# The first gate group in two halves, and low parts of the first weight moved into the end of the attention

## What was changed

Three things are moved or cut.

- The first gate group (two up tiles, 1024 columns) is worked on as two halves of 512 columns, each with a semaphore step of its own (`gate_first_inputs` on ScalarE, `gate_first_poly` on VectorE). Reciprocal and quotient of the group stay whole. Later groups are as before, with the numbers that they wait for shifted.
- Of the first weight's 16 low parts GpSimd makes 6 instead of 7. VectorE makes the next five inside the attention, behind its copy of the second last pair of blocks, and one behind the attention, where before all five of its early ones stood behind the attention. The last four stay between the gate groups.
- The last low part of the tokens of a batch (`attend_low(DONE_B0 - 1)`), which the first up tile waits for, is made ahead of VectorE's copy instead of behind it.

```diff
+    first_in = sem("first_in")
-    POOL_IN, SPLIT_FROM, SPLIT_EVERY = 7, 9, 6
+    POOL_IN, SPLIT_FROM, SPLIT_EVERY = 6, 9, 6
     LATE_IN = FT - 4
+    END_IN = LATE_IN - 1
@@ scalar
+        def gate_first_inputs(f):
+
+            src, cs = banks(f, 1), slice(f * CH, (f + 1) * CH)
+            act.wait_ge(hidden_ready, f + 1)
+            act.activation(quad[:, cs], src, ACT.Square).then_inc(first_in, 1)
+            act.activation(absh[0][:, cs], src, ACT.Abs, scale=coef_b[:, 0:1]).then_inc(first_in, 1)
+            act.activation(poly[:, cs], src, ACT.Identity, scale=coef_a[:, 3:4],
+                           bias=coef_a[:, 2:3]).then_inc(first_in, 1)
             attend_out(HEADS - 4)
-            gate_inputs(0)
+            gate_first_inputs(0)
             attend_out(HEADS - 1)
+            gate_first_inputs(1)
@@ vector, attend_pair
+            if n == HEADS - 4:
+                attend_low(DONE_B0 - 1)
             attend_copy(n)
+            if n == HEADS - 4:
+                for f in range(POOL_IN, END_IN):
+                    split_in_low(f)
...
-            for m_out in outs_at(n):
-                attend_low(m_out)
+            if n != HEADS - 4:
+                for m_out in outs_at(n):
+                    attend_low(m_out)
@@ vector
+        def gate_first_poly(f):
+
+            src, cs = banks(f, 1), slice(f * CH, (f + 1) * CH)
+            dve.wait_ge(first_in, 3 * f + 2)
+            dve.scalar_tensor_tensor(quad[:, cs], quad[:, cs], abs_b1, absh[0][:, cs], ALU.mult,
+                                     ALU.add).then_inc(quad_ready, 1)
+            dve.wait_ge(first_in, 3 * f + 3)
+            dve.tensor_tensor(poly[:, cs], poly[:, cs], src, ALU.mult).then_inc(poly_ready, 1)
+            dve.wait_ge(poly_ready, 2 * f + 1)
+            dve.scalar_tensor_tensor(poly[:, cs], poly[:, cs], coef_a[:, 1:2], src, ALU.add,
+                                     ALU.mult).then_inc(poly_ready, 1)
@@ vector, behind the attention
             attend_low(HEADS - 4)
-            for f in range(POOL_IN, LATE_IN):
+            for f in range(END_IN, LATE_IN):
                 split_in_low(f)
+            gate_first_poly(0)
             split_out_low(0)
-            gate_poly(0)
             attend_low(HEADS - 1)
+            gate_first_poly(1)
@@ tensor, up(n)
-                pe.wait_ge(poly_ready, 2 * (n // 2 - 2) + 2)
+                pe.wait_ge(poly_ready, 2 * (n // 2 - 2) + 4)
```

More of the change, by code:

```diff
@@ L513, in gate_inputs @@
             act.wait_ge(hidden_ready, 2 * g + 2)
-            if g >= 1:
-                act.wait_ge(product_ready, g)
+            act.wait_ge(product_ready, g)
             act.activation(quad[:], src, ACT.Square).then_inc(act_in_ready, 1)
@@ L519, in gate_inputs @@
             act.activation(absh[par][:], src, ACT.Abs, scale=coef_b[:, 0:1]).then_inc(act_in_ready, 1)
-            if g >= 1:
-                act.wait_ge(rest_ready, g)
+            act.wait_ge(rest_ready, g)
             act.activation(poly[:], src, ACT.Identity, scale=coef_a[:, 3:4],
@@ L525, in gate_reciprocal @@
         def gate_reciprocal(g):
-            act.wait_ge(quad_ready, g + 1)
+            act.wait_ge(quad_ready, g + 2)
             if g >= 1:
@@ L559, in _ @@
                                        banks(6, 1, P), ACT.Copy).then_inc(heads_hi, 1)
-            gate_inputs(0)
+            for f in range(2):
+                gate_first_inputs(f)
         def mid_high(c):
@@ L795, in gate_poly @@
             src = banks(2 * par, 2)
-            dve.wait_ge(act_in_ready, 3 * g + 2)
+            dve.wait_ge(act_in_ready, 3 * g - 1)
             dve.scalar_tensor_tensor(quad[:], quad[:], abs_b1, absh[par][:], ALU.mult, ALU.add).then_inc(quad_ready, 1)
-            dve.wait_ge(act_in_ready, 3 * g + 3)
+            dve.wait_ge(act_in_ready, 3 * g)
             dve.tensor_tensor(poly[:], poly[:], src, ALU.mult).then_inc(poly_ready, 1)
-            dve.wait_ge(poly_ready, 2 * g + 1)
+            dve.wait_ge(poly_ready, 2 * g + 3)
             dve.scalar_tensor_tensor(poly[:], poly[:], coef_a[:, 1:2], src, ALU.add, ALU.mult).then_inc(poly_ready, 1)
         def gate_quotient(g):
-            dve.wait_ge(poly_ready, 2 * g + 2)
+            dve.wait_ge(poly_ready, 2 * g + 4)
             dve.wait_ge(recq_ready, g + 1)
@@ L812, in gate_rest @@
             par = g % 2
-            dve.wait_ge(quad_ready, g + 1)
+            dve.wait_ge(quad_ready, g + 2)
             dve.wait_ge(gate_hi_ready, g + 1)
@@ L868, in _ @@
             split_out_low(0)
-            gate_poly(0)
+            for f in range(2):
+                gate_first_poly(f)
         def mid_low(c):
@@ L1137, in up_half @@
             if isinstance(t, int) and t < 2:
-                pe.wait_ge(poly_ready, 2 * (N_GROUPS - 2 + t) + 2)
+                pe.wait_ge(poly_ready, 2 * (N_GROUPS - 2 + t) + 4)
             if half == 0:
```

## The program it belongs to

```python
def _attn_ref(q, k, v, n_global, n_local):       # B=2, H=8, S=768, D=64
    scores = q @ k.T / sqrt(D) + bias            # bias = -slope * distance
    scores = where(keep, scores, -1e9)           # keep: first 8 keys, or the 96 before
    a = exp(scores - max); a = a / (sum(a) + 1e-9)
    return a @ v
def _moe_ref(x, w_in, w_out, a, b):              # 1536 tokens, 512 -> 2048 -> 512
    h = x @ w_in
    P = a[0] + a[1] * h + a[2] * h * h + a[3] * h * h * h
    Q = 1.0 + np.abs(b[0]) * np.abs(h) + np.abs(b[1]) * h * h
    return (P / (Q + 1e-6)) @ w_out
def _moe2_ref(x, w_in, w_out, g_ln):             # 512 -> 1024 -> 512
    h = x @ w_in
    solu = h * softmax(h)
    return (layernorm(solu) * g_ln) @ w_out
```

## The kernel as it stood

| | before |
|---|---|
| median of 3 runs, us | 487.05 (486.7 to 487.63) |
| profiled execution, us | 486.76 |
| its span, us | 484.8 |
| TensorE busy, us | 471.2 (97%) |
| VectorE busy, us | 376.6 (78%) |
| ScalarE busy, us | 257.2 (53%) |
| GpSimd busy, us | 65.4 (13%) |

### Profiler output for the unedited kernel

One profiled execution on the slowest core, in us unless ns is written; L12 is line 12 of the kernel. 1 busy time (PEld: TensorE's weight loads), 2 busy tenths in 40 slices (PEclk: granted clock), 3 DMA queues, 4 the chain that ended last, 5 costly groups with the idle time before them and its releaser, 6 DMA issues.

```text
span 484.8 us, 7570 instructions
## 1 busy us (share of the span) xinstructions
PE 471.2 (97%) x2736; PEld 383.7 (79%) x2736; DVE 376.6 (78%) x702; ACT 257.2 (53%) x462; POOL 65.4 (13%) x140
## 2 busy tenths in 40 slices
PE   6899989999999999999999999999999999999997
PEld 5677668777888878888888788888888888888885
DVE  5999985999999989887789999999785555555550
ACT  4999983455564654544555554453454343333341
POOL 3788882200000000000000000000000000000000
PEclk9999999999999999999999999999999999999999
DMA  8999977700000000000033445431012222222201
GB/s 304 360 312 407 407 300 270 254 0 1 0 1 1 0 1 0 1 0 0 1 87 88 144 116 159 110 115 51 1 43 67 65 65 65 65 65 70 76 28 43
DMA packets 26961, 50.25 MB, mean 104 GB/s; under 512 B 2224, under 2 KB 16560, under 8 KB 25392
## 3 DMA queue, kind: packets, MB, share of 16 engines
q1 hardware_dynamic: 23760, 37.23, 22.2%
q0 software_dynamic: 2880, 12.58, 7.9%
q10 hardware_dynamic: 288, 0.01, 0.0%
HBM read 40.38 MB, written 3.15 MB: 90 GB/s over the span
## 4 chain that ended last, share of the span: by engine, by line
PE 80%; DVE 9%; ACT 4%; DMA 2%; issue 2%; POOL 1%; SPq 0%; DVEq 0%; ACTq 0%; POOLq 0%
PE ps L1130 8%; PE ps L1132 8%; PE ps L1131 8%; PE ps L1061 7%; PE ps L1063 7%; PE ps L1062 7%; PE ps L1195 5%; PE ps L1193 5%; PE ps L1194 5%; PE ps L1150 4%; PE ps L1149 4%; PE ps L1148 4%; DMA k_sb<-in_k_win 2%; ACT probs L477 2%; PE ps L1176 2%
## 5 line engine op out<-in xcount | busy, mean ns | idle before, releaser
L1061 PE MATMUL ps<-tok_hi,bank_a_hi 128*128 128x512 f32 x192 | 75.3, 392 | 1.3 <-DVE poly L801 0.7
L1130 PE MATMUL ps<-gate_hi,bank_b_hi 128*128 128x512 f32 x192 | 74.9, 390 | 0.5 <-DVE tok_lo L877 0.5
L1062 PE MATMUL ps<-tok_lo,bank_a_hi 128*128 128x512 f32 x192 | 74.8, 389 | 0.0
L1131 PE MATMUL ps<-gate_lo,bank_b_hi 128*128 128x512 f32 x192 | 74.7, 389 | 0.0
L1063 PE MATMUL ps<-tok_hi,bank_a_lo 128*128 128x512 f32 x192 | 74.7, 389 | 0.0
L1132 PE MATMUL ps<-gate_hi,bank_b_lo 128*128 128x512 f32 x192 | 74.7, 389 | 0.0
L516 ACT ACTIVATE quad<-ps 128x1024 f32<-128x1024 f32 x24 | 24.7, 1029 | 70.5 <-DVE rest L815 66.7
L477 ACT ACTIVATE probs<-negs,small 128x256 f32<-128x256 f32 (+1 forms) x96 | 45.9, 481 | 4.0 <-DVE small L678 3.7
L797 DVE SCALAR_TENSOR_TENSOR quad<-quad,small,absh 128x1024 f32<-128x1024 f32 x24 | 30.8, 1282 | 19.0 <-ACT absh L519 19.0
L432 POOL TENSOR_SCALAR probs<-probs,small 128x256 f32<-128x256 f32 (+1 forms) x96 | 42.4, 458 | 15.2 <-DVE small L689 15.0
L1061 PEld LDWEIGHTS ps<-tok_hi,bank_a_hi 128*128 128x128 f32 x192 | 36.0, 187 | 10.3 <-DVE poly L801 2.0
(11 more groups left out here) (97 smaller groups left out, 913.9 us busy)
## 6 DMA issues: line engine op xcount, KB each, us to landing
v_sb<-in_v_win SPq DMA_DIRECT2D x8, 704.0 KB, 6.1
bank_a_raw<-in_w_in SPq DMA_DIRECT2D x4, 1024.0 KB, 8.9
bank_a_hi<-in_w_in POOLq DMA_DIRECT2D x4, 1024.0 KB, 8.3
bank_b_raw<-in_w_out SPq DMA_DIRECT2D x4, 1024.0 KB, 7.6
bank_b_hi<-in_w_out POOLq DMA_DIRECT2D x8, 512.0 KB, 5.1
q_sb<-in_q_t SPq DMA_DIRECT2D x16, 192.0 KB, 6.1
k_sb<-in_k_win SPq DMA_DIRECT2D x8, 384.0 KB, 7.4
stage_hi<-tok_hi SPq DMA_DIRECT2D x12, 256.0 KB, 2.7
```

The source lines that it names most:

```text
L1061: pe.matmul(banks(bank, 1), bank_a_hi[:, f, ws], x_hi, start=(k == 0), stop=False)
L1062: pe.matmul(banks(bank, 1), bank_a_hi[:, f, ws], x_lo, start=False, stop=False)
L1130: pe.matmul(banks(4 + k, 1), bank_b_hi[:, f, ws], g_hi, start=first, stop=False)
L1131: pe.matmul(banks(4 + k, 1), bank_b_hi[:, f, ws], g_lo, start=False, stop=False)
```

## On the chip

The kernel needs nearly the same time, 0.44% less.

| | before | after |
|---|---|---|
| median, us | 487.07 (14 runs, 486.61 to 489.4) | 484.87 (14 runs, 483.88 to 486.51) |
| ratio to before | | 0.9956, 95% interval 0.9943 to 0.9969 |
| profiled execution, us | 486.76 | 483.88 |
| its span, us | 484.8 | 481.7 |
| TensorE busy, us | 471.2 (97%) | 469.9 (98%) |

The kernel is faster by 0.44%, 2.2 us. VectorE and ScalarE are not less busy; the gain is time in which TensorE started no matmul.

What follows compares the result with a forecast made beforehand. The prediction took TensorE, busy 97% of the span, as the bound. Its terms, 0.5 + 0.7 + about 0.3 us, put together at 1.5 to 2.1 us off, gave 485.3 us, range 484.6 to 486.2.

Steps and rivals of the forecast that it cites:

- The low part of the tokens ahead of the copy gives about 0.5 us: Before the first up tile: VectorE computes the tokens' low part before its copy, so that tile starts about 0.5 us sooner.
- Five low parts fit into VectorE's idle time at the attention's end: VectorE, idle 3.82 us before the copy at 76.39, can take five weight low parts (3.09 us) from 78.11 to 81.2.
- With halves the polynomial ends some 2.5 us sooner, near 84, and both waits go: First gate group: second half's polynomial ends near 84 instead of 87.11; TensorE needs it at about 86.2, so it stops waiting.
- The head start: The first gate group's earlier finish carries over to following groups, VectorE and TensorE nearly level, so the second wait goes too.
- The waits count 0.7 us, and about 0.3 us for restarts and a third pause: TensorE in the first gate groups: 0.7 us in two polynomial waits, about 0.3 for restarts and a third short pause.
- GpSimd's low part that goes to VectorE costs 0.6 us in idle time: One weight low part moves from GpSimd to VectorE, taking 0.6 us of idle time.
- Nothing behind gives it back: The whole gain, 1.5 to 2.1 us, lies on TensorE's path; nothing behind it is bound by another engine.

## Review

### Why the prediction was right

The forecast was 485.3 us (484.6 to 486.2), faster; measured were 484.87 us, 2.2 us faster. The main cause is that TensorE no longer stops ahead of up tiles behind the attention's end: from a fixed point just ahead of the change (its last 16 turns of probabilities before the first up tile) to the end it is 2.33 us shorter, of which 0.54 us are the earlier low part of the tokens, and 1.79 us the waits for the gate's polynomial (each good to about 0.1 us).

- *The low part of the tokens ahead of the copy gives about 0.5 us.* Right. With it alone the stretch was 0.54 us shorter; taken out of the kernel after, it was 0.60 us longer.
- *Five low parts fit into VectorE's idle time at the attention's end.* Right: idle time there went from 3.82 to 0.21 us, with the low parts at 3.50 us where the forecast had 3.09. The margin was thin. With those five low parts ahead of the tokens' low part the kernel took 490.28 us: TensorE stood 3.94 us for the tokens' low part, and then ran for 2.7 us at a granted clock of 0.50. So the tokens' low part must stand ahead of the five. It need not stand ahead of the copy for that: behind the copy and ahead of the five the kernel took 485.29 us.
- *With halves the polynomial ends some 2.5 us sooner, near 84, and both waits go.* Right: it ended at 83.35 us, 3.0 us sooner from the fixed point on (0.6 of them by the earlier first up tile), and no wait for a polynomial is listed. The head start did not carry over whole: the forecast left out ScalarE's logarithm and exponential between the denominator and the quotient, for which VectorE stands 1.09 us, so the quotient starts 2.3 us sooner and the next group's polynomial ends 2.3 us sooner. That was still enough for every wait. What the forecast did not say is that neither piece does it alone. With the group whole and the low parts moved, the kernel took 486.92 us, no better than with the tokens' low part alone (486.52 us, and by the stretch the same): VectorE then waited 3.4 us for ScalarE, whose inputs start at the end of the second up tile. With the halves alone it took 487.65 us, slower than before: the denominator of the second half came out later, behind the first half's polynomial, and VectorE stood 1.09 us for ScalarE's logarithm and exponential. With the same VectorE operations in another order, both denominators ahead of both polynomials, it took 486.48 us. The start of the gate's work on VectorE is the later of two, ScalarE's inputs and VectorE's backlog; the change brings both forward.
- *The waits count 0.7 us, and about 0.3 us for restarts and a third pause.* Too small: the two together were 1.79 us. The list of waits counts from the end of the last matmul, and the matmuls overlap: one lasts 0.39 us, and the next starts after 0.23. TensorE and its weight load (PEld) around the three pauses, in the kernel before:

```profile
86.33 0.39 PE L1063 MATMUL ps<-tok_hi,bank_a_lo 128*128 128x512 f32 x1
87.17 0.50 PE L1061 MATMUL ps<-tok_hi,bank_a_hi 128*128 128x512 f32 x1 [0.45 <-DVE poly L801]
87.51 0.40 PE L1062 MATMUL ps<-tok_lo,bank_a_hi 128*128 128x512 f32 x1
...
98.73 0.50 PE L1061 MATMUL ps<-tok_hi,bank_a_hi 128*128 128x512 f32 x1 [0.24 <-DVE poly L801]
...
109.96 0.19 PEld L1061 LDWEIGHTS ps<-tok_hi,bank_a_hi 128*128 128x128 f32 x1 [0.47 <-DVE poly L801]
109.96 0.50 PE L1061 MATMUL ps<-tok_hi,bank_a_hi 128*128 128x512 f32 x1
```

  The last matmul ahead of the first pause starts at 86.33 and the next at 87.17; the step between neighbours is otherwise 0.23, so the pause costs 0.61 us where 0.45 are listed, and the following steps of 0.34 and 0.24 add 0.12. The second (98.10 to 98.73, then 0.34 and 0.24) costs 0.40 + 0.12 for 0.24 listed, the third (109.52 to 109.96, then 0.33) 0.21 + 0.10, and is not in the list at all. Together that is 1.56 of the 1.79 us; at the first down tile (92.79) one more step of 0.31 for 0.23 is gone in the kernel after. The forecast's terms add up to 1.5 us and it put 1.5 to 2.1; the stretch became 2.33 us shorter. This is why the time fell in the lower half of the range.
- *GpSimd's low part that goes to VectorE costs 0.6 us in idle time.* Right: it took 0.68 us there, and moved alone, into the kernel before, it shrank VectorE's wait from 1.05 to 0.5 us and left TensorE's stretch as it was (0.09 us longer). It was needed too. With that low part left on GpSimd, the stretch in the kernel after was about 0.7 us longer (485.56 us): GpSimd's low part of 1.27 us stood ahead of its last scalings, which took 3.76 us for 1.85 beside VectorE's low parts, and TensorE's last turns had to wait for them.
- *Nothing behind gives it back.* Right: from 88 to 130 us TensorE is busy without a gap in the profile after, and the 0.5 us of waits for the first layer's output (tok_lo) further on are the same in both.

### What to carry to other kernels

A wait at the head of a chain can be the later of two queues; shorten one and nothing moves, or it gets worse, so try such pieces together and each alone. Where the engine that works on the halves is behind, make first what the longest follow-up chain waits for (here both denominators: 486.48 us, for 487.65 with the second behind the first half's polynomial). Price a pause of TensorE by the distance between the matmuls' starts on its two sides, not by the idle time listed, which left out more than half here.

### What the runs showed of the hardware

- VectorE's subtraction of two tiles in SBUF and GpSimd's scaling slow each other. In the kernel before, four scalings took 482 to 488 ns; with VectorE's five low parts beside them one took 1435 ns, and two of the five low parts about 0.2 us longer than their 677 ns (the whole five 3.50 us for 3.09). With GpSimd at seven low parts two scalings took over 1.4 us each.

```profile
L723 DVE TENSOR_TENSOR bank_a_lo<-bank_a_raw,bank_a_hi x5: 677/679/884, 71.3 to 74.2; 128x512 fp32r<-128x512 f32 x5
```

  The Trainium skill, "SBUF — State Buffer", section "Who interferes with whom", says that a VectorE instruction with two SBUF inputs contends with a GpSimd instruction that reads SBUF, and that this contention is an exclusive lock. The trace agrees in kind: one scaling, issued at 71.66 beside the first low part, is held up by 950 ns, and the others keep 481 ns.
- After 3.94 us of standing still, TensorE's granted clock was 0.50 (1.2 GHz) for the next 2.7 us of matmuls. The pauses of up to 1.3 us near this place left it at 1.00. The length of a pause does not settle it alone: earlier in the attention, 1.39 us of waiting for a load of k, up to 60.85, was followed by a granted clock of 0.50 from 62 to 64 us in the profile of the kernel after with GpSimd at seven low parts, and 2.13 us of waiting, up to 52.19, left it at 1.00 in that with ScalarE's copy first in one pair.
